# Attention values: a product with two stacked unit matrices in place of transposes and a halves' sum, one scaling step on the vector engine

## The edit

A constant `two_units` (128 x 64, two unit matrices on top of each other) is made at the start. The three transposes of a group become three products of a piece of `ov` with that constant: each gives the turned piece with its halves already added, 128 x 64. The reciprocal goes ahead of the wait for PE, and one DVE multiplication reads the product from PSUM, scales it and writes `tokens`. POOL's scaling is gone; all that waited for it waits for DVE.

```diff
+    two_units = alloc(ctx, "two_units", [P, D])
...
             for i in range(GROUP):
-                m = pe.transpose(bank[:, i * P:(i + 1) * P], ov[:, g % 2, i * P:(i + 1) * P], ident[:, :])
+                m = pe.matmul(bank[:, i * D:(i + 1) * D], ov[:, g % 2, i * P:(i + 1) * P], two_units[:, :], start=True,
+                              stop=True)
             m.then_inc(s_turn)
...
-        pe.wait_ge(s_scaled, GROUPS)
+        pe.wait_ge(s_norm, 3 * GROUPS)
...
             dve.tensor_scalar(row_inv[:, u], row_sum[:, u], 1e-9, None, ALU.add).then_inc(s_norm)
-            dve.wait_ge(s_turn, g + 1)
-            dve.reduce_sum(dst, bank[:, 0:HALF].rearrange("p (j a d) -> p j d a", a=2, d=D),
-                           axis=AX.X).then_inc(s_norm)
             dve.wait_ge(s_norm, 3 * g + 1)
             dve.reciprocal(row_inv[:, u], row_inv[:, u]).then_inc(s_norm)
+            dve.wait_ge(s_turn, g + 1)
+            dve.wait_ge(s_norm, 3 * g + 2)
+            dve.tensor_tensor(dst, bank[:, 0:GROUP * D].rearrange("p (j d) -> p j d", d=D),
+                              row_inv[:, u].unsqueeze(2).to_broadcast([P, GROUP, D]), ALU.mult).then_inc(s_norm)
...
-        def scale_head(g):
...
-            pool.wait_ge(s_norm, 3 * g + 3)
-            pool.tensor_tensor(dst, dst, row_inv[:, u].unsqueeze(2).to_broadcast([P, GROUP, D]),
-                               ALU.mult).then_inc(s_scaled)
...
+        pool.tensor_tensor(two_units[:, :], ident[:, 0:D], ident[:, D:2 * D], ALU.add).then_inc(s_const)
```

More of the change, by code:

```diff
@@ L161, in lsh_attention_then_two_moe_layers @@
     s_exp, s_et, s_et_hi, s_et_lo = signal("s_exp"), signal("s_et"), signal("s_et_hi"), signal("s_et_lo")
-    s_pv, s_ov, s_turn, s_norm, s_scaled = (signal("s_pv"), signal("s_ov"), signal("s_turn"), signal("s_norm"),
-                                            signal("s_scaled"))
+    s_pv, s_ov, s_turn, s_norm = signal("s_pv"), signal("s_ov"), signal("s_turn"), signal("s_norm")
     s_rms_act, s_rms_pool = signal("s_rms_act"), signal("s_rms_pool")
@@ L179, in lsh_attention_then_two_moe_layers @@
     s_down, s_result = signal("s_down"), signal("s_result")
-    CONST, ROUTE_CONST = 4 + NBITS, 6 + E
+    CONST, ROUTE_CONST = 5 + NBITS, 6 + E
     QT0, QT1, KT0, KT1, PQ, PK, SP0, SP1 = range(8)
@@ L263, in plan_prep @@
             if part == 0 and 0 <= g - 1 < GROUPS:
-                use(("turn", g - 1), s_norm, 3 * (g - 1) + 2)
+                use(("turn", g - 1), s_norm, 3 * (g - 1) + 3)
     plan_prep()
@@ L803, in square_tile @@
         def square_tile(t):
-            act.wait_ge(s_scaled, (t // NB + 1) * 2 * H)
+            act.wait_ge(s_norm, 3 * (t // NB + 1) * 2 * H)
             if t >= 2:
@@ L870, in act_program @@
                     split_item_hi(i)
-        act.wait_ge(s_scaled, GROUPS)
+        act.wait_ge(s_norm, 3 * GROUPS)
         act.wait_ge(s_pv, GROUPS)
@@ L1104, in dve_program @@
                     split_item_lo(i)
-        dve.wait_ge(s_scaled, GROUPS)
+        dve.wait_ge(s_norm, 3 * GROUPS)
         dve.wait_ge(s_pv, GROUPS)
@@ L1297, in pool_program @@
                            pattern=[[-1, P]], channel_multiplier=1).then_inc(s_const)
-        pool.wait_ge(s_const, CONST - 1)
+        pool.wait_ge(s_const, CONST - 2)
         pool.tensor_copy(ident_b[:, :], ident[:, :]).then_inc(s_const)
+        pool.tensor_tensor(two_units[:, :], ident[:, 0:D], ident[:, D:2 * D], ALU.add).then_inc(s_const)
         pool.wait_ge(s_split_dve, 2)
@@ L1317, in pool_program @@
             h, j, g, part, prepare = at(u)
-            if part == 1 and 0 <= g - 1 < GROUPS:
-                scale_head(g - 1)
             if u < UNITS and j + 3 in BY_POOL:
```

## The computation

```python
# q, k, v: (2, 8, 768, 64); proj: (64, 6)
mask = q_bucket[:, :, :, None] == k_bucket[:, :, None, :]
scores = scale * np.matmul(q, k.transpose(0, 1, 3, 2))
scores = np.where(mask, scores, -1000000000.0)
attn = np.exp(scores - np.max(scores, axis=-1, keepdims=True))
attn = attn / (np.sum(attn, axis=-1, keepdims=True) + 1e-09)
attn_out = np.matmul(attn, v)
x = attn_out.transpose(0, 2, 1, 3).reshape(B * S, H * D)   # 1536 x 512
x = _moe_ref(x=x, **moe_kwargs)        # gated layer with norm
return _moe2_ref(x=x, **moe2_kwargs)   # routed layer
```

## Baseline

| what | value |
|---|---|
| time, median of 3 runs | 740.68 us (740.58 to 740.75) |
| profiled execution's own time | 741.44 us |
| its span in the profile | 739.6 us |
| granted TensorE clock, mean | 0.98 |
| PE busy | 705.1 us, 95% |
| DVE busy | 471.3 us, 64% |
| ACT busy | 416.4 us, 56% |
| POOL busy | 220.8 us, 30% |
| PE transpose of `ov` (L519), 96 of them | 273 ns each |
| DVE sum of the halves (L1039), 128x192 from 128x384, 32 | 551 ns each |
| DVE reciprocal (L1042), 128x3, 32 | 167 ns each |
| POOL scaling (L1275), 128x192, 32 | 506 ns each |
| DVE subtraction that reads PSUM (L1027), 128x384, 192 | 546 ns each |
| PE's waits from 20 to 296 us that the profile assigns, summed | 8.9 us |

### One profiled run, no edit

The page is one execution under the profiler, slowest core; times in us unless marked ns, Lnnn a source line. Parts: engine busy times, 40 slices in busy tenths (PEclk is TensorE's granted clock), DMA queues, the critical chain, the costliest instruction groups (busy, mean ns, idle before and its releaser), DMA issues.

```text
span 739.6 us, 11988 instructions
## 1 busy us (share of the span) xinstructions
PE 705.1 (95%) x4202; PEld 642.7 (87%) x4202; DVE 471.3 (64%) x933; ACT 416.4 (56%) x804; POOL 220.8 (30%) x219
## 2 busy tenths in 40 slices
PE   5999999999899998999999999999999996799997
PEld 4899999998788896999999999999999996588886
DVE  3999999998899998453244334233233335399994
ACT  3988888889688887453243324213223233378872
POOL 5857666677766642003000000000000000211323
PEclk9999999999999999999999999999999996799999
DMA  4122020216020001351121126111112123389992
GB/s 150 46 85 86 24 86 23 86 51 229 22 87 22 23 22 58 122 170 62 47 78 38 56 85 228 58 58 58 58 58 73 50 103 140 128 290 382 374 378 77
DMA packets 43871, 78.95 MB, mean 107 GB/s; under 512 B 3993, under 2 KB 22433, under 8 KB 43808
## 3 DMA queue, kind: packets, MB, share of 16 engines
q1 hardware_dynamic: 41680, 74.26, 30.1%
q0 software_dynamic: 1280, 3.65, 1.3%
q10 hardware_dynamic: 848, 0.22, 0.1%
HBM read 63.99 MB, written 8.39 MB: 98 GB/s over the span
## 4 chain that ended last, share of the span: by engine, by line
PE 59%; DVE 1%; DMA 1%; ACT 1%; issue 0%; POOL 0%; POOLq 0%; DVEq 0%; ACTq 0%
PE psum L584 27%; PE psum L604 14%; PE psum L708 6%; PE psum L748 6%; PE psum L622 2%; PE psum L725 1%; PE psum L614 1%; DMA x_g<-y_rows,gather_row 1%; PE psum L510 1%; PE psum L685 1%; PE psum L496 0%; PE psum L671 0%; PE psum L526 0%; PE psum L519 0%; DVE et_lo L1027 0%
## 5 line engine op out<-in xcount | busy, mean ns | idle before, releaser
L584 PE MATMUL psum<-xt_hi,w_split 128*128 128x384 f32 x768 | 206.0, 339 | 1.3 <-POOL tokens L1275 1.3
L584 PEld LDWEIGHTS psum<-xt_hi,w_split 128*128 128x128 f32 x768 | 140.5, 189 | 2.9 <-POOL tokens L1275 1.6
L1053 DVE TENSOR_TENSOR w_split<-weight_raw,w_split 128x1024 fp32r<-128x1024 f32 x100 | 118.4, 1223 | 22.2 <-ACT w_split L825 22.1
L584 PE MATMUL psum<-xt_lo,w_split 128*128 128x384 f32 x384 | 129.1, 336 | 0.0
L1127 DVE TENSOR_TENSOR act_raw<-silu,psum 128x384 f32<-128x384 f32 x48 | 26.6, 554 | 148.3 <-PE psum L584 148.3
L825 ACT CAST w_split<-weight_raw 128x1024 fp32r<-128x1024 f32 x100 | 102.0, 1052 | 7.0 <-DMA weight_raw<-in_moe_w_dram 5.9
L793 ACT CAST et_hi<-psum 128x384 fp32r<-128x384 f32 x192 | 88.1, 488 | 29.3 <-PE psum L496 28.6
L1027 DVE TENSOR_TENSOR et_lo<-psum,et_hi 128x384 fp32r<-128x384 f32 x192 | 97.0, 546 | 7.5 <-ACT et_hi L793 6.7
L800 ACT ACTIVATE exps<-masked,row_bias 128x768 f32<-128x768 f32 x96 | 91.2, 950 | 16.1 <-DVE row_bias L1018 15.3
L496 PE MATMUL psum<-ident,exps 128*128 128x128 f32 x576 | 92.5, 274 | 4.2 <-DVE et_lo L1027 3.9
L1018 DVE CUSTOM_DVE_ANT_0 masked<-psum,penalty 128x768 f32<-128x768 f32 x96 | 91.5, 954 | 6.9 <-issue 2.9
(11 more groups left out here) (144 smaller groups left out, 1159.3 us busy)
## 6 DMA issues: line engine op xcount, KB each, us to landing
weight_raw<-in_moe_w_dram SPq DMA_DIRECT2D x64, 512.0 KB, 5.2
q_lh<-q_hl SPq DMA_DIRECT2D x32, 192.0 KB, 2.9
weight_raw<-in_moe_w_gate_dram SPq DMA_DIRECT2D x12, 512.0 KB, 3.6
weight_raw<-in_moe_w_val_dram SPq DMA_DIRECT2D x12, 512.0 KB, 3.6
weight_raw<-in_moe_w_out_dram SPq DMA_DIRECT2D x12, 512.0 KB, 3.7
v_raw<-in_v_dram SPq DMA_DIRECT2D x8, 384.0 KB, 4.9
y_rows<-tokens SPq DMA_DIRECT2D x12, 256.0 KB, 2.8
out_dram<-tokens SPq DMA_DIRECT2D x12, 256.0 KB, 2.9
```

What stands on the lines that cost most here:

```text
L584: m = pe.matmul(psum[:, bank, 0:HALF], wt[:, i % SLOTS, w], x[b][:, kk, cols], start=(n == 0), stop=(n == 3 * KD - 1))
L1053: dve.tensor_tensor(w_lo[:, i % SLOTS], weight_raw[:, i % STAGES], w_hi[:, i % SLOTS].bitcast(f32), ALU.subtract).then_inc(s_lo)
```

## A guess before measuring

PE was taken to bound attention, busy 39.90 of 40 us. Added products 8.6 us, less 0.8 us at attention's end and 1.2 us absorbed in waits, gave +6.6 us: 747.3 us, 8 times in 10 between 742.5 and 750.5 us.

## Timing with the edit

New time over old: 1.0225, so slower.

The changed kernel takes 757.33 us (median of 4 runs, 756.48 to 758.02) against 740.63 us for the kernel before beside it: ratio 1.0225, 95% interval 1.0193 to 1.0257, 16.7 us slower.

The account below looks back on a forecast made before the run.

Parts of the forecast that it names:

- DVE gains little ... I count zero: DVE's normalisation in attention: multiplication about 0.35 us against 0.55 us for the sum, but two dependent waits in a row; counted zero.
- what it takes from POOL (25.99 of 40 us) is worth nothing inside the pipeline: Attention between 60 and 100 us: work taken from POOL, busy 25.99 of 40 us, saves no time inside the pipeline.
- What the change adds to PE's work there is paid nearly in full: PE in attention: 96 plain f32 products at 0.20 us instead of transposes at 0.11 us add 8.6 us.
- waits, where the forecast had 1.2 us: PE's present waits, 8.9 us in all, and its idle time after 180 us may absorb about 1.2 us.
- The end of attention: From last turn to gated layer, 1.83 us: loses POOL's 0.51 us and some DVE time, gains 0.27 us of products: -0.8 us.
- The strongest way to the other side: Each of a product's two issues costs half a transpose, PE's work stays equal: 739 us; faster by over 0.2% given 0.10.

## Review

### Why the prediction was wrong

The direction was right and the size was not: 747.3 us was forecast as the likeliest time, 757.33 us was measured, 6.8 us above the upper end of the range.

**The main cause.** Most of the added time comes from DVE, whose normalisation of a group became longer: 0.98 instead of 0.66 us in the mean from the row-sum addition to the next operation that isn't part of it, 9.6 us in sum over the first 30 of 32 groups. Time on DVE counted about in full here, although PE was the busier engine. With PE's turn of a group (its three products on `ov`) made as short as before (one record per product instead of two, the low bits left out), the changed kernel was still 11.1 us slower than the kernel before, a ratio of 1.0150, with blocks 9.3 us longer. With the row-sum addition left out, these blocks fell by 12.3 us and the ratio from 1.0225 to 1.0059, by 12.3 us. The wait of PE's transposes for DVE rose from 3.9 to 13.1 us with the change and was 0.2 us without the addition.

Two things made the block longer. The larger, 5.7 us, comes from POOL, which the change set free. In the kernel before, POOL scaled each group and waited for DVE's reciprocal to do so; its 2.85 us penalty operations, which prepare the mask of later units, stood behind that wait. Without the scaling they start at other times, some of them over DVE's normalisation, and the 128x3 addition of the row sums is held under them: it takes 0.63 us instead of 0.17 us in nine groups, and 0.68 us in four more under another POOL operation, where one was held so before. The smaller, 3.9 us, is DVE's new order: the reciprocal and the multiplication wait for the addition, and the block is 0.75 instead of 0.62 us even where nothing is held. The old order was partly shielded from holds: with POOL's penalty put ahead of its scaling in the old kernel, and nothing else, nine additions were held, but the sum of the halves began 0.07 us after them and filled the hold. Those blocks grew only to 0.76 us, and the ratio rose to 1.0058.

**The step that failed most: "DVE gains little ... I count zero".** The single sizes were good: the multiplication was put at 0.35 us and took 0.36 us. But the block went from 0.62 us to 0.75 us where POOL left it alone, and to 1.22 us where it didn't: the 9.6 us, of which the forecast had none. The dependent waits were seen and put at nothing, and it wasn't seen that a hold of the first operation would delay the whole chain.

**What failed: "what it takes from POOL (25.99 of 40 us) is worth nothing inside the pipeline".** The work may have been worth nothing, but the wait that came with it wasn't: it had kept POOL's penalties off DVE's additions. With POOL made to wait for DVE again, and nothing else, the ratio fell from 1.0225 to 1.0017, some 15 us. That is more than POOL's freedom had cost, since DVE's own penalty operations (it prepares the masks of other units) became 9.1 us shorter in that kernel, and the change hadn't lengthened them. The forecast looked at POOL's busy time and not at when its next operation would start, nor at what DVE would be doing then. The trace of before had the evidence: POOL waited 66.5 us in sum for DVE's reciprocal, and one of DVE's row-sum additions there (of 32) had been held to 0.68 us beside a POOL operation.

**What failed: "What the change adds to PE's work there is paid nearly in full".** The work itself was forecast almost exactly: 8.6 us, and the turns grew by 0.28 us each, 9.0 us. But only a part is paid. One record in place of two per product brought back 0.75% or 5.6 us of the 9.0 us, both with POOL free and with POOL made to wait; about 3.4 us lay in waits, where the forecast had 1.2 us. With the old transposes issued twice, 10.2 us of work cost 6.7 us by the ratio (3.8 to 9.6). A PE that is busy for 39.90 of 40 us isn't proof that PE sets the pace: after the change it had more work and was busy for 38.24 us. The errors on PE and on DVE had opposite signs, and PE's hid a part of DVE's.

**What held.** A plain f32 product is two records of 0.10 us each, also with 64 columns. The end of attention became 0.53 us shorter (1.83 to 1.30 us); 0.8 us was forecast. The strongest way to the other side, that each of the two records would cost only half a transpose, didn't come: the two took 0.20 us where a transpose took 0.11 us. Of one record each, three products of 64 columns took 0.34 us, as the three transposes of 128 did (0.33 us). The stage behind attention kept its length (443.5 and 441.6 us).

**What stays open.** PE's 5.6 us and DVE's 9.6 us make 15.2 of the 16.7 us; that they are the terms of a sum is an estimate, since each was measured with the other in place. Putting POOL's wait back and leaving out the addition each return some 12 to 15 us, since both take away the held additions, and each also moves something else: the first shortens DVE's penalty operations by 9.1 us, the second takes out the addition's own 0.20 us in every group. No run keeps POOL off the additions and changes nothing else. The sum of the blocks isn't all of DVE's part either: with POOL's order alone exchanged in the old kernel the blocks grew by 0.7 us and DVE's penalty operations by 1.9 us in sum, and the time by 4.3 us (2.6 to 6.0), as PE's transposes waited 9.3 us for DVE instead of 3.9 us. That a hold ahead of the subtraction for the transposes costs more than one behind it is argued from the order of work and not shown.

### What to carry to other kernels

When an operation leaves an engine, ask what that engine will do earlier, and what its next long operation will then lie upon: a wait that looks idle may hold two engines apart. In a software pipeline where several engines are over 90% busy, none of the shares says which one sets the pace; follow the ring by the waits, and price an addition to one engine by a run that adds just that. When a run puts a wait back, look at what else it moves before its whole gain is given to that wait. A chain of small operations that wait for each other makes a delay of the first count in full; put them where their result isn't awaited, or let an operation that doesn't need it run in between.

### What the runs showed of the hardware

A DVE `tensor_scalar` and a POOL operation can shut each other out, and where in POOL's operation DVE begins matters. Against POOL's penalty of 128x768 bf16 (2.85 us), DVE operations that began 0.1 to 0.6 us after it went on to 1.11 us after its start (as if their 0.41 us of work had begun at 0.70 us); those that began 0.74 to 1.6 us after it ran at once (0.17 and 0.41 us), some of them with POOL's operation lengthened to 2.97 to 3.01 us; the additions that began at 2.24 us were held to the end of POOL's operation. In the kernel before, the additions that met a penalty began 1.40 to 1.50 us after its start, in the free part. A `reciprocal` at 2.24 us wasn't held (0.17 us). Under POOL's operation on `q_split` (128x384, 1.01 us) an addition that began 0.35 us after it was held to 0.68 us, and in the kernel without the addition a `reciprocal` that began there took 0.17 us. The profile's spans of POOL are rough, but these offsets repeat from head to head.

The Trainium skill's page "SBUF — State Buffer", section "Who interferes with whom", says that `tensor_scalar` can run in a mode that takes a port pair shared with GpSimd, and that whoever issues first gets the pair for the whole instruction while the other fully blocks. By that rule DVE's additions must wait under POOL's penalty, and the trace agrees in the additions held to POOL's end (120.06 and 120.04 us). It does not agree that this lasts for the whole instruction: with POOL's wait put back, a DVE penalty operation ran its usual 0.41 us at 116.66, inside POOL's operation of 115.92 to 118.77.

PE's short products cost the same at 12, 64 and 128 columns: about 0.10 us for a one-record fp32r product of 12 columns (six from 151.94 to 152.52 us in the kernel before), 0.11 us with 64 and 0.11 us for a transpose of 128.
